# Attention: q and k of a pair in one tile, their group sums in two joint additions on GpSimd

**Profile.** One profiled execution on the slowest core, in us unless ns is written; L12 is line 12 of the kernel. 1 busy time (PEld: TensorE's weight loads), 2 busy tenths in 40 slices (PEclk: granted clock), 3 DMA queues, 4 the chain that ended last, 5 costly groups with the idle time before them and its releaser, 6 DMA issues.

```text
span 901.9 us, 16371 instructions
## 1 busy us (share of the span) xinstructions
PE 824.3 (91%) x5833; PEld 707.4 (78%) x5834; DVE 540.3 (60%) x835; ACT 399.9 (44%) x686; POOL 332.6 (37%) x440
## 2 busy tenths in 40 slices
PE   3888887999999999999999999717999999999996
PEld 2766766898998999999999899515888888888884
DVE  1899887875566566566566656394462544625621
ACT  3677775554343433433434424234352553525521
POOL 4988885433334234334333333211211212112121
PEclk9798999999999999999999999957999999999998
DMA  9799980200000000000000300325542625526110
GB/s 189 176 216 195 202 149 20 88 28 25 11 2 1 36 1 1 35 0 0 35 0 0 128 1 1 129 77 190 187 155 100 221 86 187 163 88 223 39 44 32
DMA packets 89025, 78.03 MB, mean 87 GB/s; under 512 B 64014, under 2 KB 68622, under 8 KB 88976
## 3 DMA queue, kind: packets, MB, share of 16 engines
q1 hardware_dynamic: 81968, 57.97, 24.2%
q0 software_dynamic: 3680, 11.02, 3.5%
q10 hardware_dynamic: 3328, 8.39, 2.9%
HBM read 67.91 MB, written 10.49 MB: 87 GB/s over the span
## 4 chain that ended last, share of the span: by engine, by line
PE 81%; DVE 12%; ACT 3%; issue 1%; DMA 1%; SPq 1%; POOL 1%; POOLq 0%; DVEq 0%; ACTq 0%
PE psum L1256 21%; PE psum L1343 14%; PE psum L1360 14%; PE psum L1241 7%; PE psum L1243 7%; PE psum L1242 7%; PE psum L1352 2%; PE psum L1271 2%; PE psum L1331 1%; DVE probs L872 1%; DVE sum_l L876 1%; DVE max_l L869 1%; ACT probs L668 1%; DVE probs_d L886 1%; PE psum L1265 1%
## 5 line engine op out<-in xcount | busy, mean ns | idle before, releaser
L1256 PE MATMUL psum<-w_out,g_hi 128*128 128x512 f32 x576 | 181.3, 395 | 2.0 <-POOL g_lo L578 2.0
L576 POOL TENSOR_SCALAR g_hi<-turns 128x384 fp32r<-128x384 f32 x96 | 54.4, 567 | 265.0 <-DVE turns L944 262.6
L734 ACT ACTIVATE angle<-angle 128x384 f32<-128x384 f32 x96 | 50.4, 525 | 221.1 <-DVE angle L939 221.1
L1241 PE MATMUL psum<-x_hi,w_in 128*128 128x384 f32 x384 | 132.2, 344 | 2.7 <-DVE turns L944 1.5
L1243 PE MATMUL psum<-x_hi,w_in 128*128 128x384 f32 x384 | 129.9, 338 | 0.0
L1242 PE MATMUL psum<-x_lo,w_in 128*128 (+1 forms) x384 | 128.5, 335 | 0.0
L1256 PEld LDWEIGHTS psum<-w_out,g_hi 128*128 128x128 f32 x576 | 107.1, 188 | 20.6 <-POOL g_lo L578 2.9
L944 DVE TENSOR_TENSOR turns<-angle,psum 128x384 f32<-128x384 f32 x96 | 53.2, 554 | 110.8 <-ACT angle L736 110.2
L1343 PE MATMUL psum<-w,xg_hi 128*128 128x512 f32 x352 | 113.2, 403 | 1.4 <-DVE xg_lo L1074 1.4
L1360 PE MATMUL psum<-w,hT_hi 128*128 128x512 f32 x352 | 114.1, 405 | 0.0
L1256 PE MATMUL psum<-w_out,g_lo 128*128 128x512 f32 x288 | 113.7, 395 | 0.0
(11 more groups left out here) (155 smaller groups left out, 1320.2 us busy)
## 6 DMA issues: line engine op xcount, KB each, us to landing
raw_e<-in_moe_w_dram SPq DMA_DIRECT2D x64, 512.0 KB, 5.6
q_nat<-in_q_dram SPq DMA_DIRECT2D x32, 144.0 KB, 4.1
k_nat<-in_k_dram SPq DMA_DIRECT2D x32, 144.0 KB, 4.7
v_grp<-in_v_dram SPq DMA_DIRECT2D x16, 288.0 KB
x_rows<-x SPq DMA_DIRECT2D x18, 256.0 KB, 2.1
v_win<-in_v_dram SPq DMA_DIRECT2D x64, 70.0 KB
raw<-in_moe_w_in_dram ACTq DMA_DIRECT2D x8, 512.0 KB, 5.5
raw<-in_moe_w_out_dram ACTq DMA_DIRECT2D x8, 512.0 KB, 3.5
```

The lines of the kernel that those rows point to most:

```text
L576: pool.tensor_scalar(g_hi[r][:, :], turns[r][:, :], 1.0, 1.0, ALU.mult, ALU.mult).then_inc(ghi_done, 1)
L734: act.activation(angle[r][:, :], angle[r][:, :], ACT.Abs).then_inc(act_step, 1)
L1241: pe.matmul(ps_h[r][:, 0:BT], w_in[:, 0, k, cut], hi, start=k == 0, stop=False)
L1256: ins = pe.matmul(ps_acc[t][:, :], g[r][:, cut], w_out[:, f, a, :], start=f == 0 and g is g_hi and a == 0, stop=f == FC - 1 and g is g_lo)
```

**Timings so far.**

- median of 3 runs: 911.01 us (906.82 to 912.79)
- profiled execution, its own time: 903.62 us
- span in the profile: 901.9 us
- TensorE busy: 824.3 us, 91%
- VectorE busy: 540.3 us, 60%
- ScalarE busy: 399.9 us, 44%
- GpSimd busy: 332.6 us, 37%
- mean granted clock of TensorE: 0.961
- chain that ended last, by engine: TensorE 81%, VectorE 12%, ScalarE 3%

**Computes.**

```python
q_d = q.reshape(B, H, Sd, factor, D).mean(axis=3)      # factor 4, Sd = 144
k_d = k.reshape(B, H, Sd, factor, D).mean(axis=3)
v_d = v.reshape(B, H, Sd, factor, D).mean(axis=3)
out_d = sm_attn(q_d, k_d, v_d)                         # softmax(scale * q k^T) v
out_up = np.repeat(out_d, factor, axis=2)
mask = np.abs(pos[:, None] - pos[None, :]) < factor
...
return (out_up + out_local).astype(np.float32)
```

**Change tried.** The tiles `qT` and `kT` become the two halves of one tile `qkT`, and `qd` and `kd` those of `qkd`. GpSimd adds both halves in one instruction at each of the two steps, so each pair takes two additions in place of four; both begin when all four transposed half tiles have been copied. The semaphore `qd_done` is raised by the second addition itself, once for each pair, and the waits count accordingly. The two `x_hi` tiles of the next stage trade places in memory.

```diff
--- before.py
+++ after.py
@@ -141,12 +141,10 @@
         probs_d = [place(f"probs_d{i}", [DT, 2, 2, SD], F32) for i in range(2)]
         assert at[0] <= 128 * KIB, at[0]
         place, at = region(free)
-        qT = [place(f"qT{i}", [P, S + 16], F32) for i in range(2)]
-        kT = [place(f"kT{i}", [P, S], F32) for i in range(2)]
-        qd = [place(f"qd{i}", [P, SD], F32) for i in range(2)]
-        kd = [place(f"kd{i}", [P, SD], F32) for i in range(2)]
+        qkT = [place(f"qkT{i}", [P, 2, S + 16], F32) for i in range(2)]
+        qkd = [place(f"qkd{i}", [P, 2, SD], F32) for i in range(2)]
         vd = [place(f"vd{i}", [DT, 4, D], F32) for i in range(2)]
-        half_sum = place("half_sum", [P, SD, 2], F32)
+        half_sum = place("half_sum", [P, 2, SD, 2], F32)
         v_half = place("v_half", [DT, 4, 2, D], F32)
         xd = place("xd", [P, SD], F32)
         probs_dT = place("probs_dT", [DT, 2, 2 * SD], F32)
@@ -167,8 +165,8 @@
         g_lo = [place(f"g_lo{i}", [P, BT], F32R) for i in range(2)]
         x2 = [place(f"x2_{i}", [P, DM], F32) for i in range(TT)]
         x2T = place("x2T", [P, KC, P], F32)
-        assert at[0] >= attention_end
-        x_hi = [place(f"x_hi{i}", [P, KC, BT], F32R) for i in range(2)]
+        x_hi = [place(f"x_hi{i}", [P, KC, BT], F32R) for i in (1, 0)][::-1]
+        assert at[0] - KC * BT * 4 >= attention_end
         assert base + at[0] <= nc.sbuf_usable_end
 
 
@@ -511,26 +509,21 @@
             band(slice(64, P), slice(0, last), HALO)
             band(slice(64, P), slice(last, last + 1), 2 * HALO)
             for par in range(2):
-                pool.memset(qT[par][:, S:S + 16], 0.0)
+                pool.memset(qkT[par][:, 0, S:S + 16], 0.0)
                 chain(pool.memset(probs[par][:, :, :, WIN:64], 0.0))
             pool.sem_inc(consts, 1)
 
-            def group_sums(i, m):
+            def group_sums(i):
 
                 par = i % 2
-                src, dst = ((qT, qd), (kT, kd))[m]
-                v4 = src[par][:, 0:S].rearrange("p (g j) -> p g j", j=FACTOR)
-
-                pool.wait_ge(turn_out, 4 * i + 2 * m + 2)
+                v4 = qkT[par][:, :, 0:S].rearrange("p m (g j) -> p m g j", j=FACTOR)
+
+                pool.wait_ge(turn_out, 4 * i + 4)
                 at_least(pool, scored_d, i - 1)
-                n = 4 * i + 2 * m
-                pool.tensor_tensor(half_sum[:, :, :], v4[:, :, 0:2], v4[:, :, 2:4], ALU.add).then_inc(pool_step, 1)
-                pool.wait_ge(pool_step, n + 1)
-                pool.tensor_tensor(dst[par][:, :], half_sum[:, :, 0], half_sum[:, :, 1], ALU.add)\
-                    .then_inc(pool_step, 1)
-
-                pool.wait_ge(pool_step, n + 2)
-                pool.sem_inc(qd_done, 1)
+                pool.tensor_tensor(half_sum[:, :, :, :], v4[:, :, :, 0:2], v4[:, :, :, 2:4], ALU.add).then_inc(pool_step, 1)
+                pool.wait_ge(pool_step, i + 1)
+                pool.tensor_tensor(qkd[par][:, :, :], half_sum[:, :, :, 0], half_sum[:, :, :, 1], ALU.add)\
+                    .then_inc(qd_done, 1)
 
             def v_sums(i):
                 par = i % 2
@@ -561,8 +554,7 @@
                     v_sums(i + 1)
                     norm_local(i + 1)
                 if i + 2 < PAIR_ALL:
-                    group_sums(i + 2, 0)
-                    group_sums(i + 2, 1)
+                    group_sums(i + 2)
                 if 0 <= i + 1 < PAIR_ALL:
                     norm_down(i + 1)
 
@@ -656,8 +648,8 @@
 
                 act.wait_ge(turned, 4 * i + hf + 1)
                 at_least(act, scored_l, i - 1)
-                at_least(act, qd_done, 2 * i - 2)
-                dst = (qT if hf < 2 else kT)[i % 2][:, 0:S].rearrange("p (n j) -> p j n", j=TILES)
+                at_least(act, qd_done, i - 1)
+                dst = qkT[i % 2][:, hf // 2, 0:S].rearrange("p (n j) -> p j n", j=TILES)
                 j0 = HALF * (hf % 2)
                 act.activation(dst[:, j0:j0 + HALF, :], half_view(ps_turn[hf % 2]), ACT.Copy).then_inc(turn_out, 1)
 
@@ -1145,18 +1137,18 @@
                         w0 = window_start(b)
                         for h in range(2):
                             ins = pe.matmul(ps_s[h][64 * half:64 * half + 64, t * WIN:(t + 1) * WIN],
-                                            qT[par][head[h], QB * b:QB * b + 64], kT[par][head[h], w0:w0 + WIN],
+                                            qkT[par][head[h], 0, QB * b:QB * b + 64], qkT[par][head[h], 1, w0:w0 + WIN],
                                             start=False, stop=t == 2 * SETS - 1)
                 ins.then_inc(scored_l, 1)
 
             def score_down(i):
                 par = i % 2
-                pe.wait_ge(qd_done, 2 * i + 2)
+                pe.wait_ge(qd_done, i + 1)
                 pe.wait_ge(shift_l, i + 1)
                 for c in range(2):
                     for h in range(2):
-                        ins = pe.matmul(ps_s[h][0:DT, c * SD:(c + 1) * SD], qd[par][head[h], c * DT:(c + 1) * DT],
-                                        kd[par][head[h], :], start=True, stop=True)
+                        ins = pe.matmul(ps_s[h][0:DT, c * SD:(c + 1) * SD], qkd[par][head[h], 0, c * DT:(c + 1) * DT],
+                                        qkd[par][head[h], 1, :], start=True, stop=True)
                 ins.then_inc(scored_d, 1)
 
             def probs_turn_local(i):
```

**After the run.** New time over old: 0.9955, so close to no change.

| | before | after |
|---|---|---|
| median, 20 runs each | 910.24 us | 905.81 us |
| ratio, 95% interval | | 0.9955 (0.9936 to 0.9974) |
| profiled execution, its own time | 903.62 us | 906.42 us |
| span in the profile | 901.9 us | 904.7 us |
| VectorE busy | 540.3 us | 537.9 us |

The change makes the kernel 4.1 us faster (0.0045 of 910.24). The ratio and its interval leave out two far slower runs of before, of 966.06 and 1368.05 us. The profiled execution of before, 903.62 us, is shorter than each of the 20 runs of before (904.56 us is the lowest), so the two spans are not the comparison. What the two traces can show is how the time is made up.

The account below looks back on a forecast made before the run. The prediction took VectorE's chain to bound the attention stage, with GpSimd's gain off the path. Fewer meetings of the two engines at minus 3 us and longer ones at plus 2 made minus 1 us: 910 us, range 904 to 916 us.

Parts of the forecast that it names:

- within 1%: Whole kernel: the time stays within 1% of before, chance 0.80; faster by over 1% had 0.12, slower 0.08.
- VectorE bounds the stage and GpSimd does not release it: Attention stage: the chain that ends last runs through VectorE, and nothing on VectorE waits for a semaphore of GpSimd.
- GpSimd gains 0.7 us a pair: Attention, 16 pairs: joint additions cost 1.80 instead of 2.16 us; with gaps and synchronisation about 0.7 us a pair, 11 in all.
- That lies off the path, since VectorE keeps its round: Attention stage: GpSimd's gain of 11 us in all does not itself shorten the path, as VectorE's round stays.
- The two ways of meeting, minus 3 and plus 2 us: Attention, VectorE's pieces and small operations: GpSimd asks less often, minus 3 us; each addition lasts longer, plus 2 us.
- Slower by shifted additions, 917 us: Attention: GpSimd's additions shift under VectorE's small operations and pieces, 0.4 us a pair, giving 917 us; no chance of its own.

Follow-up runs that it names:

- control: Kernel before, but TensorE weighs one half of v's sums alone and GpSimd's second addition for v writes a tile nothing reads; 894.83 us, ratio 0.9839.

**Why the prediction was right in its range and small in its gain.**

The prediction was 910 us in a range of 904 to 916 us, with "within 1%" as the likeliest case. Measured were 905.81 us against 910.24, a ratio of 0.9955. The range and the side hold; the size was 1 us forecast and 4.1 us measured.

The main cause of the gain is that VectorE is held up less by GpSimd in the attention stage. That stage handles 16 pairs of heads, one a round, and in ten of the rounds VectorE also does a "weight piece", a subtraction of 128x1024 elements for the weights of the next stage, which takes 1.21 us when nothing holds it up and took up to 2.17 us before. "Held time" is what these pieces and two small scalar operations of each round take above their shortest length. It fell from 6.85 us in the trace of before (10.14 us in a kernel whose GpSimd does the same additions) to 3.90 and 3.58 us in two traces of after. With the additions split in four again in the same tiles the kernel took 909.60 us, ratio 1.0014: the gain was gone, so it does not come from the tiles' places. With a further addition of 288 columns behind the joint ones, which leaves the sums as early as after the change, it took 912.79 us, ratio 1.0042.

**VectorE bounds the stage and GpSimd does not release it.** This was right. No semaphore of GpSimd ends a wait of VectorE. In the last four rounds, which have no piece, VectorE took 7.17 to 7.94 us before and 7.26 to 7.74 us in the two traces of after: little or nothing gained there.

**GpSimd gains 0.7 us a pair.** It gained 0.90 us (2.75 to 1.85 us from the first addition for q and k to the scaling behind them). The additions cost 1.14 + 0.67 us as forecast; gaps and steps of synchronisation gave more than was put on them.

**"That lies off the path, since VectorE keeps its round."** This is the step that failed. It took GpSimd's time as free of effect on VectorE. The 7.17 us of GpSimd's round were read from a round without a piece, and a piece holds GpSimd up by 1.04 us. With it GpSimd needed an estimated 8.21 us against VectorE's 7.7 (in the trace of before its first additions for q lie 8.1 to 8.9 us apart in the rounds with pieces), so it fell behind, came late to the scaling of the probabilities, and then held up the next piece. After the change it needs 7.31 us and is in time: from 48 us on no piece took more than 1.21 us, where before two took 2.17.

**The two ways of meeting, minus 3 and plus 2 us.** The prediction put fewer meetings at minus 3 us and longer ones at plus 2, and this is the mis-sized term. Held time fell by 3.0 to 3.3 us in all against the trace of before, and by 6.2 to 6.6 us against the kernel with the four additions split again. The cost of longer additions was real only where GpSimd was late: two early pieces of after took 1.69 and 1.58 us (1.62 and 1.24 before), and the other eight 1.21. So the plus of 2 us hardly came, as a late GpSimd had become rare. With extra work put on GpSimd behind the joint additions it did come: with 144 columns more the longest pieces took 2.58 us, with 288 columns more 2.66, in place of 2.17.

**What was given back.** The prediction had no term for the loads. TensorE's waits for loads of k rose from 0.8 to 4.3 and 5.6 us, and VectorE's waits in all from 9.04 to 10.79 and 10.11 us. Where the pieces of the kernel before could not be held up at all, since they read one input only, VectorE was held for 3.71 us, but TensorE waited 4.15 us for one load of k, and the attention stage, from its first shift of scores on VectorE to its last, took 124.55 us against 121.60 before. By these traces the loads are the next limit, close behind; no run with fewer loads tested it. Behind the feed-forward stage the executions of after took 1.6 to 3.1 us more than those with four additions, mostly with TensorE's clock down earlier (a mean of 0.61 against 0.72 over about the first 14 us); whether that belongs to the change is open.

**Slower by shifted additions, 917 us.** The rival was that GpSimd's additions move under VectorE's small operations in each pair. The time did not go that way. The mechanism was seen in small: the scalar operation on `sum_d` took 0.33 or 0.34 us in 12 of the 16 rounds of after, where 0.17 is its length alone; before it took 0.35 to 0.52 us in ten rounds and 0.17 in the other six.

What stays open: leaving out GpSimd's second addition for v, in place of joining those for q and k, cleared the long pieces too (held time 5.17 us, against 7.21 us in a control with the same values), but the kernel took 897.14 against the control's 894.83 us, with 5 and 6 runs whose intervals overlap. Moving that addition to TensorE left 5.48 us of held time and the ratio was 1.0006. And with 144 columns more behind the joint additions held time was 9.11 us, above that in the trace of before, yet the ratio was 0.9978 (0.9953 to 1.0002). So it is shown that the two additions in place of four bring the gain and that enough further work on GpSimd takes it away, but not that any room on GpSimd would bring it; part may lie in where the joint additions fall in the round. The way through held time is read from single traces, and held time differs between executions of the same work by over 3 us, so the traces give the mechanism and its order of size, and the medians give the gain.

The Trainium skill, page SBUF — State Buffer, section Who interferes with whom, has a VectorE instruction with two inputs in SBUF contending with a GpSimd instruction that reads SBUF, and a reduction never contending on this chip. The traces agree with both: an addition of 288 columns on GpSimd took 0.66 us beside a reduction of 1024 columns and 1.70 us beside a subtraction of the same length (the piece at 73.90 us in the trace of before).

**What to carry to other kernels.**

Where two engines exclude each other, add to the round of each what the other holds it up, and compare those sums: an engine that looks 0.5 us short of the limit can be 0.5 us over it. Joining small instructions on the off-path engine pays if it then arrives in time, and can cost if it is still late, because a meeting lasts longer (here 1.45 in place of 0.96 us). Before counting on the whole gain, look at the share of the DMA engines: here it was 1.04 before and 1.08 after, and longer waits, those for loads among them, took back 1.1 to 1.8 of the 3.0 to 3.3 us saved against the trace of before.

**What was not expected of the hardware.**

A VectorE operation that was already waiting did not go next. In the trace of before the piece was ready at 56.24 us, when the operation ahead of it had ended, GpSimd's scaling ended at 56.63, and yet GpSimd's next addition ran first, from 56.59, while the piece waited on; only the one after that, `qd`, gave way. The long pieces of the kernels with split additions and with further ones show the same order. The Trainium skill, page SBUF — State Buffer, section SBUF: two separate sides, says that whichever starts first gets the shared ports for the whole instruction; here GpSimd's next instruction, started 0.04 us before the one ahead of it ended by the records, came before a VectorE instruction that had asked 0.35 us earlier.

The records count this wait as part of the instruction: the piece reads 2.17 us busy, not 1.21 us with idle time before it. A busy share of VectorE therefore holds the time in which it is blocked, and only the spread of one line's durations gives it away. The row of the piece in the trace of before, between 40 and 120 us:

```profile
L855 DVE TENSOR_TENSOR w_in<-raw,w_in x6: 1210/1223/2169, 40.2 to 81.7; 128x1024 fp32r<-128x1024 f32 x6
```
